# When the attention products of a part of a pair are issued: all in one step of six, or one key tile in each

### Which function is being tuned?

```python
batch, n_heads, seq, head_dim = (2, 8, 768, 64)
mask = q_bucket[:, :, :, None] == k_bucket[:, :, None, :]
scores = scale * np.matmul(q, k.transpose(0, 1, 3, 2))
scores = np.where(mask, scores, -1000000000.0)
scores = scores - np.max(scores, axis=-1, keepdims=True)
attn = np.exp(scores)
attn = attn / (np.sum(attn, axis=-1, keepdims=True) + 1e-09)
return np.matmul(attn, v).astype(np.float32)
```

### Which lines change?

The six key tiles of a part are multiplied one after another in the step in which the first of them stood; the five steps behind it have none. The order of everything else on every engine is as before.

```diff
             if 0 <= g - T_LAG < STEPS:
                 turn(g - T_LAG)
-            if 0 <= g - PV_LAG < STEPS:
-                products(*divmod(g - PV_LAG, 6))
+            if 0 <= g - PV_LAG < STEPS and (g - PV_LAG) % 6 == 0:
+                for k in range(T):
+                    products((g - PV_LAG) // 6, k)
             if pair + 1 < NPAIRS and n in SIGNS_AT:
```

### Where does the old version spend its time?

The page is one execution under the profiler, slowest core; times in us unless marked ns, Lnnn a source line. Parts: engine busy times, 40 slices in busy tenths (PEclk is TensorE's granted clock), DMA queues, the critical chain, the costliest instruction groups (busy, mean ns, idle before and its releaser), DMA issues. The chain is left out here.

```text
span 773.0 us, 10437 instructions
## 1 busy us (share of the span) xinstructions
PE 669.9 (87%) x3758; PEld 536.1 (69%) x3759; DVE 421.8 (55%) x563; ACT 339.9 (44%) x528; POOL 334.3 (43%) x204
## 2 busy tenths in 40 slices
PE   2899999999999979306799999999766899979998
PEld 1766666666666659306699988998544688768886
DVE  5767868677686421512455455652259985542222
ACT  2666666666666623103255334551145454622200
POOL 3552835638351125361464446650056636633300
PEclk9899999999999985556989999999978999989999
DMA  7603370633706026244746667611162202122311
GB/s 175 165 2 100 113 211 11 202 91 121 211 7 233 1 96 253 87 163 137 247 156 209 212 240 244 237 62 56 58 244 68 68 1 69 55 82 82 109 42 55
DMA packets 51504, 96.10 MB, mean 124 GB/s; under 512 B 17152, under 2 KB 17152, under 8 KB 51456
## 3 DMA queue, kind: packets, MB, share of 16 engines
q1 hardware_dynamic: 49536, 89.16, 35.7%
q0 software_dynamic: 1920, 6.29, 2.3%
HBM read 69.23 MB, written 26.21 MB: 123 GB/s over the span
## 5 line engine op out<-in xcount | busy, mean ns | idle before, releaser
L880 POOL TENSOR_TENSOR w_lo<-stage,w_hi 128x1024 fp32r<-128x1024 f32 x28 | 85.2, 3060 | 91.6 <-ACT w_hi L875 91.6
L242 ACT COPY probs_t<-turned 128x768 f32<-128x768 f32 x96 | 76.7, 799 | 72.1 <-PE turned L417 70.8
L306 DVE TENSOR_REDUCE neg_max<-scores 128x1 f32<-128x768 f32 x96 | 91.6, 955 | 26.0 <-PE scores L408 21.9
L250 ACT ACTIVATE probs<-scores,neg_max 128x768 f32<-128x768 f32 x96 | 87.0, 906 | 23.9 <-DVE neg_max L306 23.9
L429 PE MATMUL pv<-probs_t,v_in 128*64 128x384 f32 x384 | 82.3, 510 | 0.9 <-DVE out_t L313 0.8
L969 PE MATMUL up<-xt_hi,w_hi 128*128 128x256 f32 x256 | 75.4, 295 | 8.1 <-issue 6.1
L417 PE MATMUL turned<-ident,probs 128*128 128x128 f32 x576 | 79.7, 275 | 0.6 <-ACT probs_t L242 0.6
L969 PE MATMUL up<-xt_hi,w_lo 128*128 128x256 f32 x256 | 74.8, 292 | 0.0
L969 PE MATMUL up<-xt_lo,w_hi 128*128 128x256 f32 x256 | 74.8, 292 | 0.0
L417 PEld LDWEIGHTS turned<-ident,probs 128*128 128x128 f32 x576 | 69.2, 142 | 6.3 <-issue 2.9
L1307 PE MATMUL y<-z_hi,wt_hi 128*128 128x512 f32 x144 | 57.9, 402 | 8.9 <-POOL wt_lo L1091 6.0
(11 more groups left out here) (196 smaller groups left out, 1455.0 us busy)
## 6 DMA issues: line engine op xcount, KB each, us to landing
stage<-in_w SPq DMA_DIRECT2D x64, 512.0 KB, 4.6
wt_raw<-in_w_tok SPq DMA_DIRECT2D x12, 768.0 KB, 4.5
x_slots<-zeros SPq DMA_DIRECT2D x7, 1024.0 KB, 6.8
y_slots<-zeros SPq DMA_DIRECT2D x7, 1024.0 KB, 8.7
q_raw<-in_qT SPq DMA_DIRECT2D x32, 192.0 KB, 4.2
k_raw<-in_kT SPq DMA_DIRECT2D x32, 192.0 KB, 4.5
x_in<-x_slots SPq DMA_DIRECT2D x10, 512.0 KB, 5.2
y_slots<-y_out SPq DMA_DIRECT2D x8, 512.0 KB, 2.8
```

The source lines that it names most:

```text
L242: nc.scalar.copy(probs_t[j % 2][:, a, :, t % 3 * P:(t % 3 + 1) * P].rearrange("k (b n) q -> k b n q", b=2), turned[:, :, 0:HALF].rearrange ...
L250: nc.scalar.activation(probs[g % 3][:].rearrange("p (b n) -> p b n", b=2), scores[g % 2][:, :, 0:HALF], ACT.Exp, bias=neg_max[:, pair, a, ...
L306: nc.vector.tensor_reduce(neg_max[:, pair, a, t:t + 1], scores[g % 2][:, :, 0:HALF], AX.XY, ALU.max, negate=True).then_inc(s_max, 1)
L880: name.tensor_tensor(w_lo[w][:, r, :], stage[:, r, :], w_hi[w][:, r, :].bitcast(F32), ALU.subtract).then_inc(done, 1)
```

### How long did it take before?

| what | value |
|---|---|
| time, median of 3 runs | 775.95 us (775.22 to 778.45) |
| span of the profiled execution | 773.0 us |
| TensorE matmuls busy, whole span | 669.9 us (87%) |
| VectorE busy | 421.8 us (55%) |
| ScalarE busy | 339.9 us (44%) |
| GpSimd busy | 334.3 us (43%) |
| TensorE busy from 140 to 180 us | 39.28 of 40 us, granted clock 1.00 |
| VectorE, ScalarE busy in the same stretch | 28.23 us, 25.54 us |

### What was predicted before the run?

The prediction took TensorE to set attention's pace, 2.66 us a step. Per pair -1.6 + 1.5 + 1.6 + 0.5 to 2, or +2 us, by eight pairs 15 us, gave 790 us, 8 in 10 between 777 and 803.

### What happened to the run time?

New time over old: 1.0196, so slower.

| | before | after |
|---|---|---|
| time, median | 775.59 us (774.0 to 778.45, 4 runs) | 791.5 us (789.32 to 792.01, 4 runs) |
| ratio after to before | | 1.0196, 95% interval 1.0159 to 1.0232 |
| span of the profiled execution | 773.0 us | 790.0 us |
| last normalisation of attention starts at | 281.08 us | 295.12 us |
| from one pair's start to the next | 32.33 us | 33.4 us twice, then 34.14 us |

"From one pair's start to the next" is the distance between the projections that wait for normalisation, one in each pair. The change costs 16 us; 14.0 of the 17 us between the two profiled spans have come by the end of attention, which the kernel before reaches at 281 us and not near 275.

What follows compares the result with a forecast made beforehand.

Steps and rivals of the forecast that it cites:

- the main step: At each pair's start, VectorE's chain starts behind the burst and loses the two products that hid it, 1.6 us.
- change-overs between kinds of work: On TensorE in attention, six product blocks in a row take 3.95 us instead of 4.8; saves 1.6 us a pair.
- light steps: Attention steps without products run at ScalarE's pace, about 1.97 us; gives back about 1.5 us over eight in a pair.
- delayed maxima: Behind the chain at each pair's start, late maxima hold the next scores; about 2 us more, summed as 0.5 to 2.
- By eight pairs 15 us: Over the attention stage, a loss of 2 us for one pair, taken by eight pairs, comes to 15 us.
- Nothing behind attention changes: After the attention stage, the rest of the kernel was claimed to stay as it was.
- The strongest way to the other side: In attention, score buffers and 1.46 us steps absorb delays, saved change-overs come out whole: 763 us; faster by over 0.5% 0.12.

### Why was the prediction right, and where its sizes were off?

The change puts the six product blocks of a part into one burst of 4 us on TensorE. The main cause of the loss: at the start of every pair a chain on VectorE (signs, reciprocals, maximum, normalisation) can begin only when the projection behind this burst is done, no product block is left to cover it, and TensorE waits 2.4 us for its end instead of 0.69, after which its clock mostly falls for 3.4 us. Most of that wait is two tiny instructions of the chain that are held by instructions of GpSimd. With the projection issued ahead of the burst and nothing else altered, the changed kernel took 772.0 us, 0.9945 of the kernel before; with only the reciprocals ahead of the signs, so that they run under the burst, it took 773.8 us. Either takes the whole loss of 16 us away.

- **790 us was forecast, 791.5 measured, and the main step is right.** The forecast said that the chain stays while the two product blocks that hid it leave, 1.6 us a pair. From the projection that starts the chain to the one that waits for it passed 6.26 us after and 6.31 before, and the wait grew by 1.7 us.
- **That the number came so near is partly luck.** The terms of the sum were -1.6 (change-overs between kinds of work), +1.5 (light steps), +1.6 (the chain) and +0.5 to 2 (delayed maxima) for a pair; they give 2 to 3.5 us, so 16 to 28 us for eight pairs, and the forecast took the lower end. A pair lost 1.07 or 1.81 us, and further losses at both ends of the stage made up for it.
- **Saved change-overs, 1.6 us a pair: right.** A burst takes 4.02 us from start to start instead of six times 0.80, which gives 2 x 0.78 = 1.56 us.
- **The steps without products, 1.5 us a pair: nearly three times too large, and not at ScalarE's pace.** The forecast gave ScalarE 0.80 + 0.91 + 0.20 = 1.91 us in a step and made it 1.97, for which it had no row. Its copies of `turned` start 1.83 us apart:

```profile
185.00 0.80 ACT L242 COPY probs_t<-turned 128x768 f32<-128x768 f32 x1
185.94 0.84 PE L417 MATMUL turned<-ident,probs 128*128 128x128 f32 x6
186.49 0.20 ACT L250 ACTIVATION_READ_ACCUMULATOR probs<-scores,neg_max 128x1 f32 x1
186.83 0.80 ACT L242 COPY probs_t<-turned 128x768 f32<-128x768 f32 x1
```

  The six transposes start 0.14 us behind the end of a copy, and the next copy starts 0.89 us behind the start of the transposes: 0.80 + 0.14 + 0.89 = 1.83. Where the transposes are long done, a copy starts 0.09 us behind the start of the read and not 0.34:

```profile
164.36 0.19 ACT L250 ACTIVATION_READ_ACCUMULATOR probs<-scores,neg_max 128x1 f32 x1
164.45 0.79 ACT L242 COPY probs_t<-turned 128x768 f32<-128x768 f32 x1
```

  So ScalarE has about 0.25 us to spare in a light step, and what paces it is the way there and back through the single `turned` buffer. This is read from the timelines; no run with a second buffer tested it. A step with a projection keeps TensorE for 2.66 - 0.80 = 1.86 us anyway and loses nothing. Only the two steps of a pair that have neither products nor projection nor turn of the output lose: before, such a step took 180.50 - 178.15 = 2.35 us, 1.55 without the products, so 2 x 0.28 = 0.56 us. Two waits that the prediction did not name add as much where the clock holds: 0.36 us for sign bits (at 101.30) and 0.20 us for VectorE's copy of `pv` ahead of a burst (at 105.25).
- **"The delayed maxima then hold the next scores, about 2 us more": this wait did not come.** From 60 to 260 us TensorE's waits are 13.1 us for the normalisation, 0.7 for sign bits and 0.4 for the copy of `pv`, and none for scores. In its place stands the clock. Where it falls behind the 2.4 us wait the pair takes 34.14 us, where it does not 33.4: 0.75 us, and the two short waits do not occur then. The prediction had no term for that. Per pair: 1.73 (wait) - 1.56 (change-overs) + 0.56 (light steps) + 0.56 (the two short waits) = 1.3 us, measured 33.4 - 32.33 = 1.07; where the clock falls 34.14 - 32.33 = 1.81. The forecast was 2.
- **"By eight pairs 15 us" stood for a sum that is not the same in each pair.** Up to the projection in the second pair, at 63.84 against 60.63, the changed kernel loses 3.2 us: 1.35 in a wait of the second burst for the copy of `pv`, 0.35 in the wait for normalisation, about 0.8 for products done (12 blocks at 0.67 against 9 at 0.80), and 0.7 not traced. The next five distances lose 169.18 - 161.66 = 7.5 us, the rest of the stage 3.3: together 14.0. In the rest of the stage three blocks fewer are left to do, but ScalarE's copies hold TensorE three times for 0.9 to 1.0 us, its clock falls, and the last burst takes 6.82 us instead of 4.09. It did so (6.8 to 6.95 us) in the two runs that took the loss away, too.
- **"Nothing behind attention changes": not contradicted.** From the last normalisation to the end passed 494.9 us against 491.9. In the profiled executions of the six other kernels, which have the same code there, it was 490.5 to 494.0, so a difference of 3 us can't be put down to the change.
- **The strongest way to the other side, 763 us, did not come in any run,** but its mechanism half did: once the chain ran under the burst, the bursts were worth 1.2 us a pair (31.11 against 32.33 us).
- **What the prediction did not see is that the chain's length is not fixed.** With a burst at the very same place but the other part of each pair spread over its steps, the chain took 4.69 us, TensorE waited 0.84 us and the kernel took 774.9 us: neither the burst ahead of the chain nor the missing cover costs the kernel anything by itself. The difference of 1.57 us to the changed kernel is two instructions on 128x12 elements that in the changed kernel wait for GpSimd. With GpSimd's subtraction held back until they were done the changed kernel took 780.5 us, though the collision partly moved on to a later instruction. How much of the 2.4 us wait is this collision can be estimated twice. The four small instructions took 2.71 us, and 0.64 where nothing met them, so 2.07 us are collision and 2.41 - 2.07 = 0.34 us of wait would be left; with GpSimd held back the scaling of q took 1.42 us instead of 0.54, and 1.21 - 0.88 = 0.33 us would be left. The kernel before has the collision too (its four small instructions took 2.76 us), with products on TensorE to hide it. So the chain kept its length because the collision stayed, for which the forecast had no reason; that too was luck. The two moves that took the whole loss away shortened the four small instructions as well (0.95 and 1.13 us), so they don't tell the place of the chain from the collision; the run with GpSimd held back does.

### What carries over to other kernels?

Work that looks like filler between dependent steps hides the other engines' chains. Before it is bunched, find the chain that starts behind the bunch and put what starts it ahead; here one move turned a loss of 2% into a gain of 0.5%. And read small instructions in a chain one by one: where one on 128x12 elements takes 1.65 us, look which instruction of another engine ends with it, and don't take its length as given.

### What did the runs show of the hardware?

- An instruction of VectorE can be held to the end of one of GpSimd, and the other way round. A 128x12 instruction of VectorE took 0.17 us with GpSimd idle and 1.65 us when it came 0.2 us behind the start of a GpSimd subtraction of 1.82 us, ending 0.03 us behind it; this held for one with a single input and a constant and for one with two inputs in SBUF, and behind a GpSimd cast too (0.80 us in the kernel before, 152.65 to 153.45, with the cast over at 153.42). GpSimd's subtraction took 2.58 us instead of 1.82 when it started at 152.82, 0.05 us behind a VectorE instruction of 0.95 us with two inputs. The maximum, which reads PSUM, took 0.94 to 0.96 us from 60 to 260 us in every run. The Trainium skill, "SBUF — State Buffer", section "Who interferes with whom", says that a VectorE instruction with two SBUF inputs contends with a GpSimd instruction that reads SBUF, that one in a 2-port mode contends with GpSimd too, and that whoever issues first has the shared ports for the whole instruction while the other is blocked. The traces here agree for GpSimd's subtractions, casts and sums. They do not for its scaling of q: with only the first part of each pair in a burst, the same two VectorE instructions took 0.17 us each at 151.08 and 151.55 while that scaling ran from 149.98 to 152.11. Why is open.
- TensorE's granted clock fell from 1.00 to 0.50 (2.4 to 1.2 GHz) after an idle time of 2.41 us that stood between long stretches of work at full clock, and stayed there about 3.4 us. A wait of 2.43 us that ended at 97.21 us was not followed by a fall, and none of the six waits of 1.21 to 1.23 us in the run with GpSimd held back was. A wait therefore costs more than its length, but not every time.
- Blocks of four product matmuls with the same shapes took 0.67 us each when they followed one another and 0.80 us when other matmuls stood between them.
